# Half of the query and value loads on ScalarE's queue, expert weights in 512 KB pieces, and the gating of the last unit on GpSimd

**Profiler page.** One profiled execution on the slowest core, in us unless ns is written; L12 is line 12 of the kernel. 1 busy time (PEld: TensorE's weight loads), 2 busy tenths in 40 slices (PEclk: granted clock), 3 DMA queues, 4 the chain that ended last, 5 costly groups with the idle time before them and its releaser, 6 DMA issues.

```text
span 290.2 us, 7910 instructions
## 1 busy us (share of the span) xinstructions
PE 250.7 (86%) x3264; PEld 208.8 (72%) x3264; DVE 181.8 (63%) x462; ACT 88.3 (30%) x145; POOL 61.8 (21%) x92
## 2 busy tenths in 40 slices
PE   0557698855999499999799998999799999999996
PEld 0546687845999499899657935556656668999995
DVE  6963667842787277888916823355886867555550
ACT  3683511210222113222236002343800003444441
POOL 9502152311325123427030321331000000000000
PEclk9999999995899779999999999999979999999999
DMA  7827866689658965660299999990000000322222
GB/s 247 351 52 252 221 189 196 183 370 262 179 149 323 288 190 153 184 203 2 78 420 419 424 416 381 436 399 24 2 0 0 0 2 0 113 93 90 80 82 90
DMA packets 20131, 54.73 MB, mean 189 GB/s; under 512 B 3744, under 2 KB 14144, under 8 KB 18432
## 3 DMA queue, kind: packets, MB, share of 16 engines
q1 hardware_dynamic: 20096, 54.23, 54.1%
HBM read 49.99 MB, written 4.23 MB: 187 GB/s over the span
## 4 chain that ended last, share of the span: by engine, by line
PE 60%; SPq 12%; DVE 11%; DMA 11%; issue 2%; ACT 2%; DVEq 0%
PE ps L935 52%; DMA attn<-kk 8%; SPq L380 5%; SPq L386 4%; PE ps L1148 3%; PE ps L1026 2%; DVE attn L701 1%; SPq L375 1%; ACT xTreg L545 1%; DMA attn<-scratch_G 1%; DMA scratch_G<-xTreg 1%; PE ps L1154 1%; DMA xTreg<-ig 1%; SPq L404 1%; DVE attn L684 1%
## 5 line engine op out<-in xcount | busy, mean ns | idle before, releaser
L935 PE MATMUL ps<-attn 128*64 128x41 f32 (+3 forms) x2016 | 92.4, 253 | 17.9 <-DMA attn<-kk 10.4
L935 PEld LDWEIGHTS ps<-attn 128*64 128x64 f32 (+1 forms) x2016 | 86.7, 141 | 25.1 <-DMA attn<-kk 10.9
L491 POOL TENSOR_TENSOR attn<-attn 128x160 f32<-128x160 f32 x48 | 21.1, 461 | 86.2 <-issue 54.4
L701 DVE SCALAR_TENSOR_TENSOR attn<-attn,small,ps 128x41 f32<-128x41 f32 x176 | 31.0, 249 | 5.0 <-PE ps L935 5.0
L545 ACT COPY xTreg<-ps 128x512 f32<-128x512 f32 x24 | 13.6, 593 | 63.8 <-PE ps L1026 63.8
L935 PE MATMUL ps<-woreg,tlow 128*128 128x320 f32 x96 | 28.0, 454 | 2.5 <-DVE tlow L885 2.5
L935 PE MATMUL ps<-Whr,Phr 128*128 128x320 f32 x96 | 30.0, 313 | 0.0
L935 PE MATMUL ps<-Whr,Plr 128*128 128x320 f32 x96 | 29.7, 309 | 0.0
L935 PE MATMUL ps<-Wlr,Phr 128*128 128x320 f32 x96 | 29.6, 309 | 0.0
L684 DVE TENSOR_TENSOR attn<-ps,attn 128x512 f32<-128x512 f32 x24 | 16.5, 688 | 19.6 <-issue 13.6
L935 PEld LDWEIGHTS ps<-woreg,tlow 128*128 128x128 f32 x96 | 18.4, 200 | 11.8 <-DVE tlow L885 4.6
(11 more groups left out here) (158 smaller groups left out, 339.8 us busy)
## 6 DMA issues: line engine op xcount, KB each, us to landing
attn<-kk SPq DMA_DIRECT2D x24, 416.0 KB, 4.5
front<-w SPq DMA_DIRECT2D x2, 2560.0 KB, 10.6
tail<-w SPq DMA_DIRECT2D x2, 2560.0 KB, 12.1
xTreg<-w SPq DMA_DIRECT2D x4, 1280.0 KB, 12.9
attn<-v SPq DMA_DIRECT2D x48, 82.0 KB, 3.2
xreg<-og SPq DMA_DIRECT2D x4, 960.0 KB, 7.0
attn<-qT SPq DMA_DIRECT2D x48, 80.0 KB
xreg<-w SPq DMA_DIRECT2D x3, 1280.0 KB, 10.9
```

The costliest lines, as they stand in the source:

```text
L491: last = g.tensor_tensor(ksb[n % 2][:, c, 0:HU * D].rearrange("r (h e) -> r h e", h=HU), knb[n % 3][:, c], last_col[:, c].unsqueeze(2).to_ ...
L701: last = v.scalar_tensor_tensor(out=C[:, cc + 1, p], in0=C[:, cc, p], scalar=dcy[:, 2 * u + p, cc:cc + 1], in1=pUv[:, p, c, 0:VW], op0=ALU ...
L935: return t_.matmul(o_, l_, r_, start=start, stop=stop)
```

**Timings so far.**

| | before |
|---|---|
| time, median of 3 runs | 290.74 us (290.41 to 292.62) |
| profiled execution, own time | 292.25 us |
| its span in the profile | 290.2 us |
| mean granted TensorE clock | 0.965 |
| TensorE matmul busy | 250.7 us (86%) |
| VectorE busy | 181.8 us (63%) |
| ScalarE busy | 88.3 us (30%) |
| GpSimd busy | 61.8 us (21%) |
| DMA moved | 54.73 MB, mean 189 GB/s |

**Task.**

```python
# stage 1, for each of 32 heads, head size 40
for t in range(S):
    m_new = np.maximum(f_gate[t] + m, i_gate[t])
    f_stab, i_stab = np.exp(f_gate[t] + m - m_new), np.exp(i_gate[t] - m_new)
    C = f_stab * C + i_stab * outer(v[t], k[t])
    n = f_stab * n + i_stab * k[t]
    y[t] = sigmoid(o_gate[t]) * (C @ q[t]) / max(abs(n @ q[t]), 1)
# stage 2: x is (3072, 320), phi (320, 32), w1 (8, 320, 1024), w2 (8, 1024, 320)
logits = x @ phi
d = softmax(logits, over tokens);  c = softmax(logits, over slots)
slot_out[e] = relu((d.T @ x)[e] @ w1[e]) @ w2[e]
x = c @ slot_out
# stage 3
out = ((x @ w_a) * (x @ w_b)) @ w_out
```

**Modification.** The second half of each block's queries and values is issued by ScalarE, right after its exponential of the block two before; the first half and the keys stay with SyncE. The first two w1 transfers become ten of 512 KB, one behind each of the blocks 6 to 15, and the last two become ten as well, after the last block. In the last unit GpSimd does the gating of the first two blocks and VectorE only their denominators; the turn of block 17 moves ahead of the last carried part, into another bank, and VectorE copies out two of the last turned blocks.

```diff
@@ SyncE, load_block
-                for hp in range(2):
-                    rows = slice(64 * hp, 64 * hp + D)
-                    sp.dma_start(qb[n % NQ][rows, :, hp, :], qT[u, hp, :, :, t0:t0 + tn]).then_inc(ld_q[n % NQ], 16)
+                sp.dma_start(qb[n % NQ][0:D, :, 0, :], qT[u, 0, :, :, t0:t0 + tn]).then_inc(ld_q[n % NQ], 16)
...
-                for par in range(2):
-
-                    sp.dma_start(vb[n % NQ][64 * par:64 * par + 64, par, 0:2 * HU * VW],
-                                 v1[u, 64 * par:64 * par + 64, blk, :]).then_inc(ld_v[n % NQ], 16)
+                sp.dma_start(vb[n % NQ][0:64, 0, 0:2 * HU * VW], v1[u, 0:64, blk, :]).then_inc(ld_v[n % NQ], 16)
@@ SyncE, blocks 4 to 23
-                if n in (8, 14):
-                    sp.dma_start(w1s[n // 12], w1[n // 12]).then_inc(ld_w1p[n // 12], 16)
+                if 6 <= n < 16:
+                    i, cols = (n - 6) // 5, slice((n - 6) % 5 * F, (n - 6) % 5 * F + F)
+                    sp.dma_start(w1s[i][:, cols], w1[i, :, cols]).then_inc(ld_w1p[i], 16)
...
             for i in (2, 3):
-                sp.dma_start(w1s[i], w1[i]).then_inc(ld_w1p[i], 16)
+                for j in range(5):
+                    cols = slice(j * F, j * F + F)
+                    sp.dma_start(w1s[i][:, cols], w1[i, :, cols]).then_inc(ld_w1p[i], 16)
@@ GpSimd, after its loop over the blocks
+            for i in range(2):
+                T, d, x = last_unit(NB - NBLK + i)
+                pool.wait_ge(den_done, NU + i)
+                pool.wait_ge(sig_done, B)
+                for p in range(2):
+                    last = g.tensor_tensor(x[:, p], x[:, p], T[:, p, :, 0:D], ALU.mult)
+                last.then_inc(last_half, 1)
+                pool.wait_ge(last_half, i + 1)
+                for p in range(2):
+                    last = g.tensor_tensor(x[:, p], x[:, p], d[:, 1, p].unsqueeze(2).to_broadcast([128, CB, D]), ALU.mult)
+                last.then_inc(last_sb, 1)
@@ ScalarE
+            def load_upper(n):
+
+                u, blk = n // NBLK, n % NBLK
+                t0, tn = blk * CB * L, CB * L
+                if n >= NQ:
+                    act.wait_ge(x_ps, n - NQ + 1)
+                    act.wait_ge(s_ps, n - NQ + 1)
+                    act.wait_ge(u_ps, n - NQ + 1)
+                    act.wait_ge(y_ps, n - NQ + 1)
+                else:
+                    act.wait_ge(zeroed, n + 1)
+                s.dma_start(qb[n % NQ][64:64 + D, :, 1, :], qT[u, 1, :, :, t0:t0 + tn]).then_inc(ld_q[n % NQ], 16)
+                s.dma_start(vb[n % NQ][64:128, 1, 0:2 * HU * VW], v1[u, 64:128, blk, :]).then_inc(ld_v[n % NQ], 16)
+
+            load_upper(0)
             act.wait_ge(ld_const, 16)
...
+            for n in range(1, NQ):
+                load_upper(n)
             for b in range(B - 1):
                 sigmoid(b)
...
                 s.activation(Eb[n % 2], psE[n % 2][:], ACT.Exp).then_inc(e_sb, 1)
+                if 2 <= n < NB - 2:
+                    load_upper(n + 2)
                 if n >= 7:
                     xT_evac(n - 7)
-            for m in range(NB - 7, NB):
+            for m in (*range(NB - 7, NB - 3), NB - 2):
                 xT_evac(m)
@@ VectorE, the end of stage 1
                 if n > NB - NBLK:
-                    x_last(n - 1)
+                    den_last(n - 1)
...
             gather(NB - 1)
+            den_last(NB - 1)
             x_last(NB - 1)
+            for m in (NB - 3, NB - 1):
+                v_.wait_ge(t_ps, m + 1)
+                v.tensor_copy(turned(m), turn_ps(m)[:, :]).then_inc(xT_sv, 1)
@@ TensorE
                 inner(n)
+                if n == NB - 1:
+                    turn(n - 6)
                 carried(n)
-                if n >= 6:
+                if 6 <= n < NB - 1:
                     turn(n - 6)
```

More of the change, by code:

```diff
@@ L276, in build @@
             sem(n) for n in ("e_sb", "w_sb", "ks_sb", "t_sb", "x_sb", "xT_sb"))
+        xT_sv, last_half = sem("xT_sv"), sem("last_half")
         last_sb, c_step, den_done, gate_done = sem("last_sb"), sem("c_step"), sem("den_done"), sem("gate_done")
@@ L341, in turn_ps, with turned, last_unit @@
         def turn_ps(m):
-            return psT if m < NB - 6 else [psT, psE[0], psE[1]][(m - NB) % 3]
+            return psT if m < NB - 7 else [psE[0], psE[1], psT][(m - NB + 7) % 3]
+        def turned(m):
+            u, blk = m // NBLK, m % NBLK
+            return xT[:, u % 2, u // 2, CB * blk:CB * blk + CB].rearrange("r c t -> r (c t)")
+        def last_unit(n):
+            chunks = slice(n % NBLK * CB, n % NBLK * CB + CB)
+            T, d = Tb[(NU - 1) % 2][:, :, chunks], dnb[(NU - 1) % 2][:, :, :, chunks]
+            return T, d, xtok[:, B - 1, chunks, 80:160].rearrange("r c (p d) -> r p c d", p=2)
         def dt_ps(i):
@@ L507, in _ @@
             pool.wait_ge(t_sb, NB)
-            pool.wait_ge(last_sb, NBLK)
+            pool.wait_ge(x_sb, NU)
+            pool.wait_ge(last_sb, 2)
             g.memset(dz[0:64, :, :, SLOTS:2 * SLOTS], 0.0)
@@ L542, in xT_evac @@
             def xT_evac(m):
-                u, blk = m // NBLK, m % NBLK
                 act.wait_ge(t_ps, m + 1)
-                s.copy(xT[:, u % 2, u // 2, CB * blk:CB * blk + CB].rearrange("r c t -> r (c t)"),
-                       turn_ps(m)[:, :]).then_inc(xT_sb, 1)
+                s.copy(turned(m), turn_ps(m)[:, :]).then_inc(xT_sb, 1)
             for n in range(NB):
@@ L727, in x_out, with den_last @@
                 v.tensor_tensor(x, x, Tb[u % 2][:, :, :, 0:D], ALU.mult).then_inc(x_sb, 1)
[L729 to L733, removed]
+            def den_last(n):
+                T, d, x = last_unit(n)
                 v_.wait_ge(t_sb, n + 1)
@@ L736, in x_last @@
                 chain(v.tensor_scalar(d[:, 0], d[:, 0], 1.0, None, ALU.max))
+                v.reciprocal(d[:, 1], d[:, 0]).then_inc(den_done, 1)
+            def x_last(n):
+                T, d, x = last_unit(n)
                 v_.wait_ge(sig_done, B)
[L738 to L741, removed]
+                v_.wait_ge(den_done, NU + 2)
+                chain(v.tensor_tensor(x, x, T[:, :, :, 0:D], ALU.mult))
+                v.tensor_tensor(x, x, d[:, 1].unsqueeze(3).to_broadcast([128, 2, CB, D]), ALU.mult).then_inc(x_sb, 1)
             weights(0)
@@ L1012, in turn @@
                 u, blk = m // NBLK, m % NBLK
-                if u < NU - 1:
+                if u < NU - 1 or blk == NBLK - 1:
                     pe.wait_ge(x_sb, u + 1)
@@ L1018, in turn @@
                     pe.wait_ge(eGt_done, 1)
-                elif m <= NB - 6:
+                elif m < NB - 7:
                     pe.wait_ge(xT_sb, m)
-                elif m <= NB - 4:
+                elif m < NB - 5:
                     pe.wait_ge(e_sb, NB)
@@ L1064, in _ @@
             keep_clock(ps[3], GAP_LOGITS)
-            pe.wait_ge(xT_sb, NB)
+            pe.wait_ge(xT_sb, NB - 2)
+            pe.wait_ge(xT_sv, 2)
             pe.wait_ge(ld_phi, 16)
@@ L1123, in hidden @@
                 for i in range(4):
-                    pe.wait_ge(ld_w1p[i], 16)
+                    pe.wait_ge(ld_w1p[i], 16 * 5)
                 for k in range(5):
```

**Outcome.** Run time went down by 4.6%.

| | before | changed |
|---|---|---|
| time, median of 4 runs | 290.69 us (290.41 to 292.62) | 277.82 us (276.35 to 279.06) |
| ratio to before, 95% interval | | 0.954 (0.948 to 0.961) |
| profiled execution: own time, span | 292.25 us, 290.2 us | 279.06 us, 277.3 us |
| mean granted TensorE clock | 0.965 | 0.993 |

The kernel is 12.9 us faster. In both cases the profiled execution is one of the longer ones: 1.6 us over the median before, 1.2 us after. One of the four executions of the variant with whole early transfers (287.76 us) fell in a slower state and is left out of that variant's time.

What follows compares the result with a forecast made beforehand. TensorE was taken to bound stage 1 at about 4.06 us a block, except at two waits for keys. The sum was 290.7 - 15.9 (waits) + 1.5 (pieces) - 0.8 (end) = 275.5 us, range 272.5 to 281.

Steps and rivals of the forecast that it cites:

- The two waits go: Stage 1: TensorE's two waits for keys behind 2,560 KB w1 transfers vanish, saving 9.6 and 6.3 us, 15.9 us in all.
- the keys issued three blocks ahead: Stage 1 loads: keys are issued three blocks before use, one reason both waits (15.9 us) were expected to go.
- The pieces are charged 1.5 us: Ten stage 1 blocks with a 512 KB piece: DMA engines nearly full, so 1.5 us is added to the time.
- its own bracket: DMA time per block with a piece: 2.4 us plus 1.3 to 2.4, giving 3.7 to 4.8 us against 4.06.
- The blocks' own share: Stage 1 DMA engines: busy 0.58 with the blocks' loads alone, 2.4 us of each block.
- The start gains nothing: Start of stage 1: ScalarE's issues delay its first exponential by about a microsecond; SyncE's shorter queue gives that back.
- ScalarE's issues fit into its idle time: Stage 1 blocks: ScalarE's two issues fit its 2.42 us idle before each copy of a turned block, costing nothing.
- The end gains 0.8 us: End of stage 1: VectorE loses two gatings, two copies leave ScalarE's chain; about 0.8 us less before the logits.
- strongest counter: Ten blocks with pieces: late transfers and blocked ScalarE issues stretch each by 1.8 us, giving 293.5 us; slower by over 1%: 0.02.
- A rival, that a second queue carries the loads past the weights: Follow-up with whole early transfers: half of a block's loads pass the weights; 281 us or less, ratio under 0.967; no chance given.

**Why the prediction was right, and which of its terms were wrong.**

**The main cause.** The time fell by 12.9 us, from 290.69 to 277.82 us, mainly because TensorE no longer stands still, and then runs at half its clock, behind two weight transfers of 2,560 KB: 9.7 of the profiled 12.9 us are in the stretch between the exponentials of block 6 and block 16, where the two waits were (2.7 are at the start and 1.0 at the end of stage 1). What each half of the change does there:

| block 6 to block 16, us | no weights in it | ten pieces, every second block | ten pieces, block after block | two whole transfers |
|---|---|---|---|---|
| all loads issued by SyncE | 43.99 | not run | 50.67 | 58.34 |
| half of queries and values issued by ScalarE | 41.87 | 44.71 | 48.66 | 54.54 |

Each number is from one profiled execution. That of the kernel before was 1.6 us over its median, and a second execution with the loads of the changed kernel (with only the end of stage 1 put back) took 47.55 us in place of 48.66, so a difference of about 1 us says little. Cutting the weights up takes 7.7 us off this stretch with the one queue and 5.9 us with two; the second queue takes off 3.8 us beside whole transfers and 2.0 us beside pieces. By the medians of whole runs the pieces alone gave 4.9 us (285.44 us), and the second queue with the new end but with whole early transfers about 9 us (281.13 us). Together that is more than the 12.9 us of the whole change: the two halves overlap, as in the table, where 7.7 and 3.8 us stand against 9.7. So neither half of the change is the cause by itself, and the second queue had a larger part than the prediction gave it.

**The two waits go: right.** The prediction took 15.9 us for them, from the distance between two exponentials at either place (13.64 and 10.34 us) less a block. With the weights left out of stage 1 in the kernel before, the stretch fell by 58.34 - 43.99 = 14.4 us, and with ScalarE's issues as well by 16.5 us. The granted clock belongs to it: it read 0.70 and 0.79 from 60 to 80 us, which is time at 1.2 instead of 2.4 GHz after a wait of 6.71 us, and 1.00 there in the changed kernel, whose longest wait is 1.60 us. The clock's part can be told from the wait's: the two waits took 6.71 and 3.68 us, and the other 5.5 of the 15.9 us are work at the lower clock (the scores behind the wait took 4.92 us there and 2.67 at full clock). One premise was wrong all the same. The prediction had the keys issued three blocks ahead; the buffers are three deep, but in the kernel before SyncE issued the keys behind the first transfer at 56.96 us, only about 5 us before TensorE wanted them.

**The pieces are charged 1.5 us: this is the step that failed.** They cost 48.66 - 41.87 = 6.8 us. The prediction worked out 3.7 to 4.8 us of transfers for a block of 4.06 us, called that nearly full, and then charged close to the lower end of its own bracket: the upper end is 0.7 us a block over, 7 us for ten blocks. Measured, a block took 4.87 us on average with the DMA engines 0.99 busy (60 to 90 us), which is 4.8 us of transfers for each block, the upper end. The engines stayed at 0.95 to 1.04 for 50 us, the keys took 7.7 us to land instead of 4.5, and the loads came in as late as they were needed: block 14's keys at 84.4 us and the last of its queries at 85.1, with TensorE starting its scores at 85.18 after 1.60 us of waiting. ScalarE had issued its half of these queries at 75.03 us, 10.1 us before they were in; it issues them two blocks ahead, which is 8.1 to 8.5 us of undisturbed time. Without weights in stage 1, with the same order of issues, the same load had landed after 3.3 us, and no wait for a load was left. So it is the load on the DMA engines that made these issues late.

Two things put the measured load near the upper end. The blocks' own share was read from one window of ten microseconds, 0.58; the next window of the same trace reads 0.72, and without weights in stage 1 it is 0.67 over 30 us (two queues), 2.8 us of a block of 4.19. The other is that packets take longer in company: one of 4,096 B took 239 ns on average (from the packets between 60 and 90 us) where it shares the engines with a block's small packets, and 161 ns where only weights move (134 to 144 us). My estimate from these packet times is 128 x 239 ns / 16 = 1.9 us for a piece instead of 1.3, which with the blocks' 2.8 us gives 4.7 us, close to the 4.8 measured. With the pieces on every second block 4.0 of the 6.8 us went from the profiled execution. How much of it a typical run gains is not shown: the median fell by only 1.65 us, and the intervals of the two overlap.

**The start gains nothing: wrong, the other way.** The prediction let ScalarE's delay and SyncE's shorter queue cancel. ScalarE's first exponential does come later, at 24.14 instead of 23.49 us. But SyncE's issues take about 1.4 us less for each block (a query transfer of 0.8 and a value transfer of 0.6 us), and the loads of the blocks 1 to 3 and the exponents of the second unit are issued one behind the other there. The exponential of block 3 comes at 34.01 instead of 36.66 us, and the 2.66 us stay. In the five profiled runs with ScalarE's issues the exponential of block 6 lies between 45.4 and 46.5 us, in the three without them between 48.1 and 48.5.

**ScalarE's issues fit into its idle time: right.** They take 0.81 and 0.52 us behind each exponential, and the next one still starts 0.45 us after ScalarE's last copy, as before. What the prediction did not see is that SyncE's issues were themselves nearly a bound: about 3.2 us a block, 4.1 with a piece, and about 1.2 us for the exponents every third block. With the pieces alone SyncE stood waiting for only 0.4 us between 48 and 100 us, and the DMA engines were 0.88 busy from 60 to 90 us; with two queues they were 0.99 busy. The bound moved from SyncE's issuing to the DMA engines. Without any weights in stage 1 the two-queue kernel is 2.1 us faster over these ten blocks.

**The end gains 0.8 us: right.** From the last exponential to the logits it took 11.61 us before and 10.66 us after, and 11.78 us with the old end put back into the changed kernel (one execution). All four profiled runs with the old end took 11.6 to 11.8 us, and all four with the new one 10.65 to 10.68.

**The sum.** Predicted were -15.9 + 1.5 - 0.8 = -15.2 us. In the profiled executions it is -14.4 for the weights taken out, -2.1 for the second queue without them, +6.8 for the pieces put back, -2.7 at the start, -1.0 at the end and +0.4 elsewhere, together -12.9. The total came near partly by luck. A charge 5.3 us too small and 1.5 us too much for the waits made the forecast too fast by 6.8 us; 4.8 us of gains that were left out, at the start and from the shorter issuing, took most of that back. How much goes to the waits and how much to the second queue depends on the order in which they are taken out. The prediction's strongest counter, loads that stay late in all ten blocks, is what happened in part: it cost 6.8 us and not the 18 us that would have made the kernel slower. ScalarE's issues did not block: behind the blocks 8 to 15 each started 0.13 to 0.14 us after the exponential.

**A rival, that a second queue carries the loads past the weights, falls.** With whole transfers and half of the loads issued by ScalarE two waits of 3.37 and 4.96 us remained. The second was for queries that ScalarE had issued itself: they were issued 0.2 us after the weights, and the last share landed 13 us later, against 3.3 us without weights in stage 1. Both queues run on the same DMA engines, as the Trainium skill states in "DMA: Bandwidth & Descriptors", section "Issuing engines are not separate DMA queues". The Trainium skill also says there that issuing from several engines saves only the time of the issue, which is usually small beside the transfer. Here it was not small: it is the 2.1 us of the ten blocks, and by the timeline also the 2.7 us of the start.

**What stays open.** In the changed kernel TensorE stopped once for 1.21 us in the middle of a group of matmuls that waits for no semaphore, and with the pieces spread once for 2.25 us. Both lie just behind or on a 16,384 B packet of the instruction queue (54.70 to 55.93 us and 47.65 to 48.77 us). That would fit instructions that arrive late behind full DMA engines. But 17 such packets start in the changed kernel between 23 and 126 us, so that one is near proves little, and no run isolates the cause.

**What to carry to other kernels.**

A large transfer in a queue delays everything that is issued behind it, and here a second queue did not get around it, since both share the DMA engines: cut it up, and put no more of it beside a block than the engines have room for. When the bracket for a stage's transfers reaches past the stage's time, as 3.7 to 4.8 us did for a block of 4.06, expect the loads to be late and work out what the upper end costs; here it was the one measured. Read the transfers' own share over several blocks, since one ten-microsecond window read 0.58 and the next 0.72. Add up the issue times of the engine that issues the loads as well; at 4.1 us for a block of 4.06 us they are a bound of their own, which the share of busy time does not show.

**What the runs showed of the hardware that was not expected.**

- A packet's time on its DMA engine depends on its company: 4,096 B took 239 ns among the small packets of the blocks and 161 ns among its like. A budget for a piece from the undisturbed time comes out at 1.3 us, from the time in the mix at 1.9.
- A small load can be held up far longer than its size tells. Queries of 80 KB took 13 us to land beside a 2,560 KB transfer of the other queue, whose 20,480 B packets took 0.86 us each, and 3.3 us without it.
- The releaser that the profile names can be the wrong one of two late loads: the wait of 1.60 us is put down to the keys (84.4 us), while the queries were full at 85.1 us and the wait ended at 85.18 us. Where a wait counts several loads, the semaphores of all of them have to be read.
- Moving 5.1 MB out of stage 1 altogether gave 6.8 us there and cost 5.8 us behind it, by the profiled executions; the whole times, 279.33 and 277.82 us, are not told apart. The pieces in stage 1 are not free, and moving them later was not shown to be better or worse.
- TensorE's clock made a wait dearer than its length: the two waits of 6.71 and 3.68 us lengthened the distance between exponentials by 15.9 us, as the granted clock was at half for 10.2 and 6.8 us from 63.9 and 98.0 us on.
